# Fused activation functions, eight hidden-tile slots and block sums on VectorE in an attention-plus-two-MLP kernel

## What was changed

- The gate is one function of ScalarE, in place: Silu, with one multiply by the value on VectorE, in place of Sigmoid and two multiplies; in the second MLP Gelu_apprx_sigmoid, with no multiply, in place of Sigmoid and one.
- The value tiles have four slots in the first MLP and eight in the second (four before), the gate tiles four (two before). A tile of the second MLP is stored when ScalarE has made it.
- The first hidden tiles of both second halves are loaded in units 5 and 22, not 16 and 28. The middle weights come in three transfers, and the next weight block is loaded a unit earlier.
- The token sums of blocks 1, 2, 4 and 5 are made on VectorE (`t_op`), placed between its other steps; those of block 3, which fall into the second half of the first MLP, stay on GpSimd. Token operands are split four and six steps ahead, not three.
- The first four operands of weight block 0 are split in the last pairs of attention, not after it.
- At the start of the second halves the splits of the last weights are spread among those of the tiles.

```diff
--- before.py
+++ after.py
@@ -99,9 +99,8 @@
...
         u2 = at("u2", 192512, [P, 2, HB])
-        g_ring = at("g_ring", 195584, [P, 2, HB])
-        sg_ring = at("sg_ring", 195584, [P, 4, HB])
-        v_ring = at("v_ring", 201728, [P, 4, HB])
+        g_ring = at("g_ring", 195584, [P, 4, HB])
+        v_ring = at("v_ring", 195584, [P, 8, HB])
         tt_mid = row(201728, ("t_a_mid", [P, 2, HB], F32), ("t_b_mid", [P, 2, HB], F32))
...
@@ -109,7 +108,8 @@
...
         wm_main = at("wm_main", 43008, [P, 10, 2, DM], F32R)
-        wm_end = at("wm_end", 138240, [P, 2, 2, DM], F32R)
+        wm_10 = at("wm_10", 189440, [P, 2, DM], F32R)
+        wm_11 = at("wm_11", 195584, [P, 2, DM], F32R)
         wo_0 = at("wo_0", 0, [P, 10, 2, DM], F32R)
...
@@ -258,9 +257,16 @@
...
             return (hid1 if stage == 1 else hid2)[f], HB * (2 * g + TILE_T[q])
+        def v_slot(i):
+
+            return 4 + i % 4 if i < 4 * N1 else (i - 4 * N1) % 8
+
         def stored(i):
-            return hid_stored[i % 4], 16 * (i // 4 + 1)
+            slot = v_slot(i)
+            if i < 4 * N1:
+                return hid_stored[slot], 16 * (i // 4 + 1)
+            return hid_stored[slot], 16 * ((N1 if slot >= 4 else 0) + (i - 4 * N1) // 8 + 1)
         def tile_of(m):
...
@@ -425,8 +431,12 @@
...
                 dst, token = tile_row(n, q, r)
-                sp.wait_ge(hid_made, i + 1)
-                sp.dma_start(dst[:, token:token + HB], v_ring[:, i % 4]).then_inc(stored(i)[0], 16)
+                if n < N1:
+                    sp.wait_ge(hid_made, i + 1)
+                else:
+                    sp.wait_ge(act_done, i + 1)
+                sp.dma_start(dst[:, token:token + HB], v_ring[:, v_slot(i)]
+                             ).then_inc(stored(i)[0], 16)
             def store_unit(n, q):
...
@@ -457,15 +467,17 @@
...
                         load_w(n // 3 + 1)
-                if n == 15:
-                    sp.wait_ge(mm_done, 14 * 16)
-                    sp.dma_start(wm_raw[:], w_mid.rearrange("(f p) n -> p f n", p=P)
-                                 ).then_inc(wm_in, 16)
-                if n == 16:
-                    load_w(NJ1)
+                if n == 5:
                     sp.wait_ge(x_lo, 3 * OPS)
...
                         load_hid(m)
+                if n == 15:
+                    sp.wait_ge(mm_done, 14 * 16)
+                    for i in range(3):
+                        sp.dma_start(wm_raw[:, 4 * i:4 * i + 4],
+                                     w_mid[4 * P * i:4 * P * (i + 1)].rearrange(
+                                         "(f p) n -> p f n", p=P)).then_inc(wm_in[i], 16)
+                    load_w(NJ1)
             for m in range(HS_RING, B1_TILES):
...
@@ -479,7 +491,7 @@
...
                             load_wo(t)
-                    if q == 2 and n == 28:
+                    if q == 2 and n == 22:
                         sp.wait_ge(x_lo, 6 * OPS)
...
@@ -1002,11 +1014,11 @@
...
                 if n < N1 and r == 0:
-                    return g_ring[:, i % 2]
+                    return g_ring[:, i % 4]
                 done, count = stored(i)
...
                     dve.wait_ge(done, count - 16)
-                return v_ring[:, i % 4]
+                return v_ring[:, v_slot(i)]
             def bank(at_bank, r):
...
@@ -1041,42 +1053,69 @@
             def finish_tile(n, q):
-                if n < N1:
-                    i = tile(n, q, 0)
-                    dve.wait_ge(sig_done, i + 1)
-                    nc.vector.tensor_tensor(sg_ring[:, 2 + i % 2], g_ring[:, i % 2],
-                                            sg_ring[:, 2 + i % 2], ALU.mult).then_inc(gated, 1)
-                    dve.wait_ge(gated, i + 1)
-                    nc.vector.tensor_tensor(v_ring[:, i % 4], v_ring[:, i % 4],
-                                            sg_ring[:, 2 + i % 2], ALU.mult).then_inc(hid_made, 1)
-                    return
-                for r in range(2):
-                    i = tile(n, q, r)
-                    dve.wait_ge(sig_done, i + 1)
-                    nc.vector.tensor_tensor(v_ring[:, i % 4], v_ring[:, i % 4], sg_ring[:, i % 4],
-                                            ALU.mult).then_inc(hid_made, 1)
+                i = tile(n, q, 0)
+                dve.wait_ge(act_done, i + 1)
+                dve.wait_ge(c_made, 8 * n + 2 * q + 2)
+                nc.vector.tensor_tensor(v_ring[:, v_slot(i)], v_ring[:, v_slot(i)],
+                                        g_ring[:, i % 4], ALU.mult).then_inc(hid_made, 1)
+
+            def t_op(e, n):
+
+                half = 2 * (e % 3)
+                (t_1, t_2, t_3) = t_bufs(e)
+                if n == 0:
+                    if e == 0:
+                        dve.wait_ge(phi_s_made, PAIRS)
+                    else:
+                        dve.wait_ge(x_lo, OPS * e - 3)
+                    if e >= 3:
+                        dve.wait_ge(y_read, 4 * (e - 2))
+                    if e == 4:
+                        dve.wait_ge(hh_lo, B1_TILES)
+                    args = (pieces(t_1), x_half(half + 1, 0), x_half(half, 0))
+                elif n == 1:
+                    dve.wait_ge(x_t, 4 * e + 1)
+                    if e:
+                        dve.wait_ge(x_lo, OPS * e - 1)
+                    args = (pieces(t_2), x_half(half + 1, 1), pieces(t_1))
+                elif n == 2:
+                    args = (pieces(t_3), x_half(half + 1, 1), x_half(half + 1, 0))
+                else:
+                    dve.wait_ge(x_lo, OPS * e + 3)
+                    args = (pieces(t_2), pieces(t_2), x_half(half, 1))
+                nc.vector.tensor_tensor(*args, ALU.subtract).then_inc(x_t, 1)
+
+            T_STEP = {1: {2: 0, 3: 1, 4: 2, 6: 3}, 2: {0: 0, 1: 1, 3: 2, 4: 3}}
+
+            LEAD = {1: 4, 2: 6}
             def besides(n, k):
                 if first_j(n):
-                    e = x_turn(n)
-                    if e % 3 < 2 and k >= 4:
-                        x_lo_op(e + 1, k - 4)
-                    if e != 3 and k + 3 < OPS:
-                        x_lo_op(e, k + 3)
+                    e, lead = x_turn(n), LEAD[place(n)[0]]
+                    if e != 3 and k + lead < OPS:
+                        x_lo_op(e, k + lead)
+                    n_t = T_STEP[place(n)[0]].get(k)
+                    if e % 3 < 2 and n_t in (0, 1):
+                        t_op(e + 1, n_t)
+                    if e % 3 < 2 and k + lead >= OPS:
+                        x_lo_op(e + 1, k + lead - OPS)
+                    if e % 3 < 2 and n_t in (2, 3):
+                        t_op(e + 1, n_t)
                 if n in (N1 - 1, N - 1) and k >= 3:
...
                 besides(n, 0)
-                if n not in (0, N1):
+                if 0 < n < N1:
                     finish_tile(n - 1, 3)
...
                 c_11(n, 1)
-                finish_tile(n, 0)
                 besides(n, 2)
+                if n < N1:
+                    finish_tile(n, 0)
                 besides(n, 3)
...
@@ -1084,42 +1123,30 @@
...
                 c_21(n, 1)
-                finish_tile(n, 1)
+                if n < N1:
+                    finish_tile(n, 1)
                 besides(n, 6)
...
                 c_12(n, 1)
-                finish_tile(n, 2)
-                if n in (N1 - 1, N - 1):
+                if n < N1:
+                    finish_tile(n, 2)
+                if n == N1 - 1:
                     finish_tile(n, 3)
-
-            def t_op(n):
-
-                (t_1, t_2, t_3) = t_bufs(0)
-                if n == 0:
-                    dve.wait_ge(phi_s_made, PAIRS)
-                    args = (pieces(t_1), x_half(1, 0), x_half(0, 0))
-                elif n == 1:
-                    dve.wait_ge(x_t, 1)
-                    args = (pieces(t_2), x_half(1, 1), pieces(t_1))
-                elif n == 2:
-                    args = (pieces(t_3), x_half(1, 1), x_half(1, 0))
-                else:
-                    args = (pieces(t_2), pieces(t_2), x_half(0, 1))
-                nc.vector.tensor_tensor(*args, ALU.subtract).then_inc(x_t, 1)
             lo_p(PAIRS - 1, 1)
             lo_p(PAIRS - 1, 2)
-            t_op(0)
-            t_op(1)
+            t_op(0, 0)
+            t_op(0, 1)
             lo_p(PAIRS - 1, 3)
...
             lo_p(PAIRS - 1, 6)
-            t_op(2)
+            t_op(0, 2)
             x_lo_op(0, 2)
-            t_op(3)
+            t_op(0, 3)
+            x_lo_op(0, 3)
             dve.wait_ge(o_done, PAIRS)
...
@@ -1204,6 +1242,8 @@
...
                 exp_unit(m, par, 0)
+                for n_w in early:
+                    w_hi_op(0, n_w)
                 if not final:
...
@@ -1237,23 +1277,12 @@
...
             pair(0, 0, first=True)
-            with act.Fori(0, PAIRS // 2 - 1) as i:
+            with act.Fori(0, PAIRS // 2 - 2) as i:
                 pair(2 * i + 1, 1)
                 pair(2 * i + 2, 0)
+            pair(PAIRS - 3, 1, early=(0, 1))
+            pair(PAIRS - 2, 0, early=(2, 3))
```

(163 more changed lines are left out.)

## The program it belongs to

```python
# attention: q, k, v (4, 8, 576, 64), all fp32
scores = scale * np.matmul(q, k.transpose(0, 1, 3, 2))     # causal mask, softmax -> a
local = np.matmul(a, v)
mem_out = phi(q) @ M_prev / (phi(q) @ z_prev + 1e-06)       # per head
x = g * mem_out + (1 - g) * local                           # as (2304 tokens, 512)
# first MLP, d_ff 1536
gate = x @ w_gate
x = (gate * (1.0 / (1.0 + np.exp(-gate))) * (x @ w_val)) @ w_out
# second MLP, d_ff 2048
h = x @ w_in
out = (h * (1.0 / (1.0 + np.exp(-1.702 * h)))) @ w_out2
```

## Where the time went without the edit

| what | value |
| --- | --- |
| median of 3 runs | 1144.85 us (1142.93 to 1145.56) |
| the profiled execution's own time | 1144.76 us |
| its span in the trace | 1142.9 us |
| TensorE busy | 1070.4 us, 94% |
| VectorE busy | 704.4 us, 62% |
| ScalarE busy | 559.3 us, 49% |
| GpSimd busy | 408.9 us, 36% |
| TensorE's share of the chain that ended last | 73% |
| mean granted clock | 0.984 |

### Profiler output for the unedited kernel

How to read it: one execution, slowest core, us unless ns; L and a number is a source line. 1 busy time by engine, 2 the same in 40 slices (tenths; PEclk the granted TensorE clock), 3 DMA queues, 4 the chain that set the end, 5 groups by cost and what they waited for, 6 DMA issues and landing times.

```text
span 1142.9 us, 19099 instructions
## 1 busy us (share of the span) xinstructions
PE 1070.4 (94%) x6136; PEld 980.8 (86%) x6136; DVE 704.4 (62%) x1491; ACT 559.3 (49%) x1265; POOL 408.9 (36%) x399
## 2 busy tenths in 40 slices
PE   5999999998879999999989999987999979999998
PEld 3788888887769999999989999977999977888886
DVE  6799999998897666666562433278566563222221
ACT  4677778777544434434433334255455542333332
POOL 4665667566664315313252300226153231000000
PEclk9999999999998999999989999998999989999999
DMA  6222212210112122121633333122443354444442
GB/s 159 46 53 64 63 43 54 64 44 1 52 40 80 55 93 87 56 92 57 230 95 93 96 88 93 54 81 97 157 148 111 134 170 140 125 125 124 125 125 68
DMA packets 125908, 105.24 MB, mean 92 GB/s; under 512 B 66576, under 2 KB 119824, under 8 KB 125712
## 3 DMA queue, kind: packets, MB, share of 16 engines
q1 hardware_dynamic: 123248, 99.65, 29.1%
q10 hardware_dynamic: 2592, 4.72, 1.2%
HBM read 66.59 MB, written 37.75 MB: 91 GB/s over the span
## 4 chain that ended last, share of the span: by engine, by line
PE 73%; DVE 8%; issue 7%; ACT 7%; DMA 3%; POOL 2%; SPq 0%; DVEq 0%; ACTq 0%; POOLq 0%
PE psum L529 23%; PE psum L531 22%; PE psum L530 22%; ACT prob L1192 3%; PE psum L564 2%; PE psum L504 2%; PE psum L592 2%; DMA hid<-v_ring 2%; DVE v_ring L1056 1%; DVE xop L992 1%; DVE sg_ring L1047 1%; ACT pT_h L1168 1%; ACT xop L1273 1%; ACT qlast_h L1154 1%; DMA wo_raw<-in_moe_w_out_dram 1%
## 5 line engine op out<-in xcount | busy, mean ns | idle before, releaser
L529 PE MATMUL psum<-xop,wop 128*128 128x384 f32 x840 | 287.1, 342 | 39.4 <-ACT u L1303 14.5
L531 PE MATMUL psum<-xop,wop 128*128 128x384 f32 x840 | 284.4, 339 | 0.0
L530 PE MATMUL psum<-xop,wop 128*128 128x384 f32 x840 | 284.3, 338 | 0.0
L998 DVE TENSOR_TENSOR hh<-hs,hh 128x384 fp32r<-128x384 f32 x168 | 107.3, 648 | 208.6 <-ACT hh L1297 208.6
L529 PEld LDWEIGHTS psum<-xop,wop 128*128 128x128 f32 x840 | 160.4, 191 | 46.8 <-issue 22.0
L1297 ACT CAST hh<-hs 128x384 fp32r<-128x384 f32 x168 | 86.2, 513 | 227.1 <-PE psum L531 209.5
L530 PEld LDWEIGHTS psum<-xop,wop 128*128 128x128 f32 x840 | 160.7, 191 | 0.0
L531 PEld LDWEIGHTS psum<-xop,wop 128*128 128x128 f32 x840 | 160.4, 191 | 0.0
L1544 POOL TENSOR_TENSOR wop<-wst,wop 128x512 fp32r<-128x512 f32 x50 | 68.8, 1386 | 198.2 <-ACT wop L1255 197.7
L529 PE MATMUL psum<-wo,hh 128*128 128x512 f32 x288 | 113.0, 392 | 2.4 <-DVE hh L998 2.4
L531 PE MATMUL psum<-wo,hh 128*128 128x512 f32 x288 | 112.5, 391 | 0.0
(11 more groups left out here) (153 smaller groups left out, 2172.9 us busy)
## 6 DMA issues: line engine op xcount, KB each, us to landing
hid<-v_ring SPq DMA_DIRECT2D x168, 192.0 KB, 1.9
hs<-hid SPq DMA_DIRECT2D x168, 192.0 KB, 2.4
out_dram<-yo ACTq DMA_DIRECT2D x18, 256.0 KB, 3.1
q_in<-in_q_dram SPq DMA_DIRECT2D x32, 128.0 KB, 2.4
k_in<-in_k_dram SPq DMA_DIRECT2D x32, 128.0 KB, 2.5
v_in<-in_v_dram SPq DMA_DIRECT2D x32, 128.0 KB, 2.3
wst<-in_moe_w_in_dram SPq DMA_DIRECT2D x8, 512.0 KB, 4.7
wo_raw<-in_moe_w_out_dram SPq DMA_DIRECT2D x16, 256.0 KB, 4.7
```

Of the source, the lines that this page charges most:

```text
L529: nc.tensor.matmul(dst, ah, bh, start=start, stop=False, skip_group_check=True)
L530: nc.tensor.matmul(dst, ah, bl, start=False, stop=False, skip_group_check=True)
L531: return nc.tensor.matmul(dst, al, bh, start=False, stop=stop, skip_group_check=True)
L998: nc.vector.tensor_tensor(hh[:, slot, 1], hs[:, slot], hh[:, slot, 0], ALU.subtract).then_inc(hh_lo, 1)
```

## A guess before measuring

Outside attention the prediction took TensorE as the bound except at a few hand-overs, with VectorE the limit at the two starts. Terms -9 -9 -2 -5 -1 -3 +2 = -27 us gave 1118 us, range 1106 to 1133.

## On the chip

Run time went down by 2.4%.

The changed kernel takes 1117.16 us (median of 4 runs, 1116.18 to 1119.01) where the kernel before took 1145.03 us: a ratio of 0.9762, 95% interval 0.9743 to 0.978. The span of the profiled execution is 1117.2 us, after 1142.9 us.

A forecast was written before the change was run, and what follows sets the result against it.

The forecast's parts named there:

- The step that failed: Both MLP starts: eight sums (7.5 us) replace nine multiplies (7.9 us) on VectorE; gain is GpSimd contention, plus its second-start chain.
- The starts: Start of each of the two MLPs: 8 to 10 us shorter each, entered in the sum as 9 us each.
- The middle hand-over: Between the halves of the first MLP: fewer gate multiplies before the last stores save 2 us.
- The stall behind stores: Where a tile waits for its slot's store: eight slots end the wait, saving 1 us in all.
- The last hand-over: Between the second MLP's halves: the 2.98 us chain of multiplies before the last stores goes, saving 5 us.
- The clock behind attention: Outside attention, in and behind the windows where TensorE stands still: fewer idle spells return about 3 us of clock.
- The cost in attention: Last attention pairs: four weight splits put there cost about 2 us.

## Afterwards

### Why the prediction was right in its time and wrong in its account

The forecast was 1118 us, the time is 1117.16 us, and the direction and the whole of the sum (-27 us, measured -27.9) held. Several terms did not, and their errors cancelled, so that the time came out this close is luck. Below, lengths of stretches are of one profiled execution of each kernel; there the changed kernel is 25.7 us shorter.

- **The main cause is the fused gate.** It takes a multiply of 128 x 384 per hidden tile out of VectorE's in-order queue, where it stood ahead of additions that TensorE and ScalarE waited for: on the chain of work through the first MLP's start the two multiplies per tile held about 8.7 of 64.2 us. Put alone into the kernel before, it brought it from 1143.5 to 1115.61 us (ratio 0.9738, interval 0.97 to 0.9776); the complete change gave 0.9762 (0.9743 to 0.978). One VectorE operation per tile put back into the changed kernel, in the same place, brought it to 1135.34 us.
- **The step that failed: that the gain at the two starts was the contention with GpSimd, VectorE's own work staying level.** The contention was real: VectorE's low parts, the subtractions that give the low halves of the token operands, took 1.69 us before and 1.02 us after. It did not set the time. With the four blocks' sums back on GpSimd the changed kernel took 1116.21 us and its starts were no longer; with the gate alone changed the low parts took 1.89 us and the first start still only 59.8 us, against 64.2 us before. The prediction set eight sums against nine multiplies as equal work and left the contention as the gain. The runs pair them otherwise: eight sums on VectorE cost what the contention had cost (46.3 us of VectorE's time in the first start with them, 46.1 us with them on GpSimd), and the multiplies are the gain. Nor did VectorE's total work set the time: with the operation put back it was busy 53.2 us in a first start of 65.0 us, before 57.6 us in one of 64.2 us. Why the multiplies count for more than slowed low parts is read from the chain of work and not tested by a run that moved the multiplies alone.
- **The starts were mis-sized**: 9 us each was forecast; 4.7 and 5.5 us came. With the extra operation both were back at 65.0 and 62.0 us (64.2 and 61.9 before), so these gains are the gate's, part of them through the clock. Idle time of TensorE remained (11.0 of 59.5 and 8.6 of 56.4 us).
- **The middle hand-over was mis-sized the other way**: 2 us forecast, 6.9 measured. The chain of four multiplies before the load, two of which took 1.5 to 1.6 us each beside GpSimd, became one of 0.56 us, and the granted clock there stayed at 1.00, where it had been 0.87. The gate alone gave 6.5 of the 6.9 us. The operation put back cost only 2.9 us, so the rest of the change holds some 4 us while a multiply is there. The traces put half of it in that chain: it takes 4.2 us before, where GpSimd splits the last middle weights beside it, and 2.1 us with the operation put back, where those splits come later, spread among the tiles, and GpSimd stands still. No run tried that part alone.
- **The stall behind stores was mis-sized**: 1 us forecast, 6.8 measured in units 21 to 28 of the second MLP. The forecast gave it to the eight slots. Four slots in the changed kernel left these units at 116.5 us; the operation with eight slots took 118.4 us, and with four slots and the sums on GpSimd 121.5 us, near the 123.3 us of before. VectorE waited for stores there for 21.4 us before, 20.3 us with the operation and four slots, 11.9 us with four slots alone and not at all with eight; TensorE waited in the first two only. With the short way from addition to store what is left of the waits stays hidden; the slots help only where that way is long.
- **The last hand-over held about in size, and not in its cause**: 5 us forecast, 4.0 us measured from unit 29 to the end. The four multiplies of 2.98 us before the last loads are gone as forecast, but the time at half clock there fell from 10.2 to 3.4 us, worth at most 3.4 of the 4.0 us, and with the operation put back together with four slots and the sums on GpSimd the stretch took 218.6 us, no longer than the changed kernel's 219.4 us. That the chain by itself gave these 4 us is therefore not shown.
- **The clock behind attention was worth more than the 3 us forecast, and is no term of its own.** Between the first 290 us and the last 5 us the trace of before has 34.1 us at the half level (1.2 GHz), the changed one 20.5, the gate alone 6.8. At half speed a microsecond does half the work: (34.1 - 20.5) / 2 = 6.8 us at most. Each fall lies behind a spell in which TensorE stood still, so this time is part of what the stretches above gained. Over the whole span the mean granted clock is 0.984 in both kernels' profiled executions, as the changed one had more time at half level in attention.
- **The cost in attention held in size**: about 2 us forecast, 1.9 us measured. The five other runs with the early weight splits started the first MLP 0.8 to 3.3 us later than the kernel before, the one without them 0.3 us earlier. No run moved the splits alone, and the time at half clock in attention was 3.4 us before and 13.6 us after, which can make up to 5 us, so this is not shown.

Sums on VectorE, eight slots, earlier loads, spread splits and early splits therefore bring nothing measurable together once the gate is fused: their whole is the difference between 0.9738 and 0.9762, and the intervals overlap.

### What to carry to other kernels

In an in-order queue ask of every operation which awaited result stands behind it, not how busy the engine is: one operation of 0.55 us per tile (0.7 to 0.8 us on average at the starts) was worth 18 us here, though its engine was idle 12 of 65 and 18 of 62 us in the stretches that grew most, while contention that nearly doubled the low parts (1.89 against 1.02 us) made the first start only 0.3 us longer (59.8 against 59.5 us) once one multiply per tile was gone. Look first whether one function of the activation engine replaces function and multiply. When several remedies for one stall are put in together, try each alone: here one did it all, and the others paid (about 4 us for slots and sums together) only while the delay that it removed was there.

### What the runs showed of the hardware

- The fused functions cost no more than the sigmoid: 526 ns before and after per 128 x 384 tile in the first MLP, 525 and 524 ns in the second. The Trainium skill, ScalarE: Activation LUTs, section "What ACT_TABLE_LOAD costs", says that an activation runs at one element per cycle and lane for every function; the trace agrees in that these three functions cost the same. The price is one more table load: the changed kernel has one at its first Silu (L1357) and one at its first Gelu (L1362), 1283 ns each, where the kernel before had one for Sigmoid. The same section gives about 1283 ns for a load, and the trace agrees with 1283 ns.

```profile
L1357 ACT ACT_TABLE_LOAD x1 | 1.3, 1283 | 0.0
L1362 ACT ACT_TABLE_LOAD x1 | 1.3, 1283 | 0.0
```

- Beside a busy GpSimd, VectorE's operations with both inputs in SBUF grew (0.94 to 1.89 us for 768 elements, 0.55 to 0.85 us on average for a multiply of 384), but additions with one input in PSUM stayed at 0.55 us. The Trainium skill, GPSIMD Engine Reference, section "1. Specifications", names contention with VectorE instructions that have two SBUF inputs; the trace agrees. The additions, which TensorE waits for, were therefore slowed only by what stood ahead of them. TensorE waited for low parts too, 3.5 us in the first start with the gate alone changed, so the contention was not quite free there.
